# Two blocks of a pair in one operation over 1024 columns: ReLU, squares and low parts

### What does this kernel compute?

```python
x = conv(x, softmax(weight))      # causal, 7 taps, one weight row for each of 8 groups of 24 channels
h = np.maximum(x @ w_in1, 0.0)    # x: 16384 tokens x 192; w_in1: 192 x 2048
x = (h * h) @ w_out1              # w_out1: 2048 x 192
h = x @ w_in2
g = np.where(h > 0, h, np.exp(np.minimum(h, 0)) - 1)
out = g @ w_out2
```

### What does the change do?

The buffers of a pair's two blocks now lie side by side in one tensor of 128 x 2 x 512, in SBUF and in PSUM. In the first MLP, ReLU and both squares are one operation each over both blocks, and in both MLPs the low parts are one subtraction over both. The semaphores rise by 2 in one step. The ELU's own operations and all matmuls keep their size and number.

```diff
-        relu = [sb(f"relu{s}", [P, N]) for s in range(4)]
-        act32 = [sb(f"act32_{s}", [P, N]) for s in range(4)]
-        act_hi = [sb(f"act_hi{s}", [P, N], F32R) for s in range(4)]
-        act_lo = [sb(f"act_lo{s}", [P, N], F32R) for s in range(4)]
+        relu = [sb(f"relu{s}", [P, 2, N]) for s in range(2)]
+        act32 = [sb(f"act32_{s}", [P, 2, N]) for s in range(2)]
+        act_hi = [sb(f"act_hi{s}", [P, 2, N], F32R) for s in range(2)]
+        act_lo = [sb(f"act_lo{s}", [P, 2, N], F32R) for s in range(2)]
...
-        bank_h = [psum(f"bank_h{s}") for s in range(4)]
+        bank_h = [psum(f"bank_h{s}", (P, 2, N)) for s in range(2)]
...
             def relu_pair(b, h, q, between):
                 rounds = relus_before(b, h) + 2 * q
                 act.wait_ge(h_ready, pairs_before(b, h) + q + 1)
-                for t in range(2):
-                    s = 2 * (q % 2) + t
-                    act.activation(relu[s][:, :], bank_h[s][:, :], ACT.Relu).then_inc(relu_done, 1)
+                s = q % 2
+                act.activation(relu[s][:, :, :], bank_h[s][:, :, :], ACT.Relu).then_inc(relu_done, 2)
                 reuse(b, h, q)
-                for t in range(2):
-                    s = 2 * (q % 2) + t
-                    act.wait_ge(relu_done, rounds + t + 1)
-                    act.activation(act_hi[s][:, :], relu[s][:, :], ACT.Square).then_inc(hi_ready, 1)
+                act.wait_ge(relu_done, rounds + 2)
+                act.activation(act_hi[s][:, :, :], relu[s][:, :, :], ACT.Square).then_inc(hi_ready, 2)
                 between(0)
                 between(1)
-                for t in range(2):
-                    s = 2 * (q % 2) + t
-                    act.activation(act32[s][:, :], relu[s][:, :], ACT.Square).then_inc(square_done, 1)
+                act.activation(act32[s][:, :, :], relu[s][:, :, :], ACT.Square).then_inc(square_done, 2)
...
-            def lo_part(b, h, q, t):
-                s = 2 * (q % 2) + t
-                if t == 0 and not (isinstance(b, int) and b == 0 and h == 0 and q < 2):
+            def lo_part(b, h, q):
+                s = q % 2
+                if not (isinstance(b, int) and b == 0 and h == 0 and q < 2):
 
                     dve.wait_ge(lo_read, pairs_before(b, h) + q - 1)
-                dve.wait_ge(hi_ready, STEPS * (2 * b + h) + 2 * q + t + 1)
-                dve.tensor_tensor(act_lo[s][:, :], act32[s][:, :], act_hi[s][:, :].bitcast(F32), ALU.subtract)\
-                   .then_inc(lo_ready, 1)
+                dve.wait_ge(hi_ready, STEPS * (2 * b + h) + 2 * q + 2)
+                dve.tensor_tensor(act_lo[s][:, :, :], act32[s][:, :, :], act_hi[s][:, :, :].bitcast(F32), ALU.subtract)\
+                   .then_inc(lo_ready, 2)
...
                         if kind[h] == 0:
                             bank_sums(b, kind, h, q)
-                            for t in range(2):
-                                dve.wait_ge(square_done, relus_before(b, h) + 2 * q + t + 1)
-                                lo_part(b, h, q, t)
+                            dve.wait_ge(square_done, relus_before(b, h) + 2 * q + 2)
+                            lo_part(b, h, q)
                         else:
                             for t in range(2):
                                 elu(b, h, q, t)
                             bank_sums(b, kind, h, q)
-                            for t in range(2):
-                                lo_part(b, h, q, t)
+                            lo_part(b, h, q)
```

More of the change, by code:

```diff
@@ L44, in sb, with psum @@
             return ctx.enter_context(nc.sbuf_tensor(name, shape, dt))
-        def psum(name):
-            return ctx.enter_context(nc.psum_tensor(name, [P, N], F32))
+        def psum(name, shape=(P, N)):
+            return ctx.enter_context(nc.psum_tensor(name, list(shape), F32))
         def sem(name):
@@ L306, in up @@
                     for t, rows in enumerate(ROWS):
-                        done = pe.matmul(bank_h[2 * (q % 2) + t][:, :], weights[m][rows, i, cols],
+                        done = pe.matmul(bank_h[q % 2][:, t, :], weights[m][rows, i, cols],
                                          mov[h][rows, part, :], start=n == 0, stop=n == len(products) - 1)
@@ L314, in product @@
                     for t, rows in enumerate(ROWS):
-                        done = pe.matmul(bank_h[2 * q + t][:, :], weights[0][rows, i, q * P:(q + 1) * P],
+                        done = pe.matmul(bank_h[q][:, t, :], weights[0][rows, i, q * P:(q + 1) * P],
                                          mov[0][rows, part, :], start=start, stop=stop)
@@ L322, in first_ups @@
                     for t, rows in enumerate(ROWS):
-                        pe.matmul(bank_h[2 + t][:, 0:2 * P], up_hi[0][rows, 0, 0:P], up_hi[0][rows, 1, 0:2 * P],
+                        pe.matmul(bank_h[1][:, t, 0:2 * P], up_hi[0][rows, 0, 0:P], up_hi[0][rows, 1, 0:2 * P],
                                   start=True, stop=True)
@@ L357, in hi_products @@
                 def hi_products(t, columns, banks):
-                    f, s = q + PAIRS * t, 2 * (q % 2) + t
+                    f = q + PAIRS * t
                     for n, cols in enumerate(columns):
                         for rows, bank in zip(ROWS, banks):
-                            done = pe.matmul(bank[:, :], down[kind[h]][rows, f, cols], act_hi[s][rows, :],
+                            done = pe.matmul(bank[:, :], down[kind[h]][rows, f, cols], act_hi[q % 2][rows, t, :],
                                              start=first and t == 0 and n == 0, stop=False)
@@ L379, in lo_products @@
             def lo_products(kind, h, q, t, cols, banks):
-                f, s = q + PAIRS * t, 2 * (q % 2) + t
+                f = q + PAIRS * t
                 for rows, bank in zip(ROWS, banks):
-                    done = pe.matmul(bank[:, :], down[kind[h]][rows, f, cols], act_lo[s][rows, :],
+                    done = pe.matmul(bank[:, :], down[kind[h]][rows, f, cols], act_lo[q % 2][rows, t, :],
                                      start=False, stop=q == PAIRS - 1 and t == 1)
@@ L517, in elu_pair @@
                 for t in range(2):
-                    act.activation(expo[t][:, :], bank_h[2 * (q % 2) + t][:, :], ACT.Exp).then_inc(exp_done, 1)
+                    act.activation(expo[t][:, :], bank_h[q % 2][:, t, :], ACT.Exp).then_inc(exp_done, 1)
                 reuse(b, h, q)
                 for t in range(2):
-                    s = 2 * (q % 2) + t
                     act.wait_ge(elu_done, rounds + t + 1)
-                    act.copy(act_hi[s][:, :], act32[s][:, :]).then_inc(hi_ready, 1)
+                    act.copy(act_hi[q % 2][:, t, :], act32[q % 2][:, t, :]).then_inc(hi_ready, 1)
                     between(t)
@@ L644, in out_sum @@
                 add_b_lo(half, out_b)
-            def lo_part(b, h, q, t):
-                s = 2 * (q % 2) + t
-                if t == 0 and not (isinstance(b, int) and b == 0 and h == 0 and q < 2):
+            def lo_part(b, h, q):
+                s = q % 2
+                if not (isinstance(b, int) and b == 0 and h == 0 and q < 2):
                     dve.wait_ge(lo_read, pairs_before(b, h) + q - 1)
-                dve.wait_ge(hi_ready, STEPS * (2 * b + h) + 2 * q + t + 1)
-                dve.tensor_tensor(act_lo[s][:, :], act32[s][:, :], act_hi[s][:, :].bitcast(F32), ALU.subtract)\
-                   .then_inc(lo_ready, 1)
+                dve.wait_ge(hi_ready, STEPS * (2 * b + h) + 2 * q + 2)
+                dve.tensor_tensor(act_lo[s][:, :, :], act32[s][:, :, :], act_hi[s][:, :, :].bitcast(F32), ALU.subtract)\
+                   .then_inc(lo_ready, 2)
             def elu(b, h, q, t):
-                s, rounds = 2 * (q % 2) + t, elus_before(b, h) + 2 * q + t
+                s, rounds = q % 2, elus_before(b, h) + 2 * q + t
                 dve.wait_ge(exp_done, rounds + 1)
@@ L659, in elu @@
                 dve.wait_ge(neg_done, rounds + 1)
-                dve.tensor_tensor(act32[s][:, :], bank_h[s][:, :], expo[t][:, :], ALU.max).then_inc(elu_done, 1)
+                dve.tensor_tensor(act32[s][:, t, :], bank_h[s][:, t, :], expo[t][:, :], ALU.max).then_inc(elu_done, 1)
             def split_mid(q, first, half, tile, parity, to):
```

### What did one profiled run look like?

How to read it: one execution, slowest core, us unless ns; L and a number is a source line. 1 busy time by engine, 2 the same in 40 slices (tenths; PEclk the granted TensorE clock), 3 DMA queues, 4 the chain that set the end, 5 groups by cost and what they waited for, 6 DMA issues and landing times.

```text
span 2242.1 us, 51934 instructions
## 1 busy us (share of the span) xinstructions
PE 2219.2 (99%) x19504; PEld 1861.0 (83%) x19504; DVE 1743.1 (78%) x2907; ACT 1543.8 (69%) x2829; POOL 48.7 (2%) x35
## 2 busy tenths in 40 slices
PE   7999999999999999999999999999999999999999
PEld 6899988888888888888888888888888888888887
DVE  8878787777777787877778777777778787787878
ACT  5767667776677766676766777667776677766675
POOL 5300000000000000000000000000000000000000
PEclk9999999999999999999999999999999999999999
DMA  4111011110111101111101111011110111110101
GB/s 132 47 42 30 24 36 40 31 30 26 33 40 31 30 27 37 36 31 40 30 24 36 40 31 30 26 33 40 31 30 26 35 38 31 40 30 24 36 21 29
DMA packets 80727, 78.85 MB, mean 35 GB/s; under 512 B 5056, under 2 KB 70592, under 8 KB 80704
## 3 DMA queue, kind: packets, MB, share of 16 engines
q1 hardware_dynamic: 80128, 78.15, 13.4%
q10 hardware_dynamic: 576, 0.39, 0.1%
HBM read 24.26 MB, written 12.58 MB: 16 GB/s over the span
## 4 chain that ended last, share of the span: by engine, by line
PE 97%; DVE 1%; ACT 0%; issue 0%; DMA 0%; ACTq 0%; DVEq 0%
PE bank_h L307 46%; PE bank_a L361 21%; PE bank_b L382 10%; PE bank_a L382 10%; PE bank_b L361 10%; DVE act_lo L652 0%; DVE conv_b L596 0%; PE bank_h L315 0%; ACT act_hi L507 0%; DMA x_cols<-in_x_dram 0%; DVE conv_b L607 0%; ACT relu L502 0%; ACT act L512 0%; DMA mov_b<-mov_b 0%; DVE conv_a L596 0%
## 5 line engine op out<-in xcount | busy, mean ns | idle before, releaser
L652 DVE TENSOR_TENSOR act_lo<-act,act_hi 128x512 fp32r<-128x512 f32 x1024 | 688.8, 696 | 240.5 <-ACT act L512 219.8
L361 PE MATMUL bank_a<-act_hi,down 64*128 64x512 f32 x4096 | 627.8, 388 | 1.6 <-ACT act_hi L507 1.6
L523 ACT CAST act_hi<-act 128x512 fp32r<-128x512 f32 x512 | 319.9, 625 | 343.5 <-DVE act L660 343.4
L361 PEld LDWEIGHTS bank_a<-act_hi,down 64*128 64x128 f32 x4096 | 388.7, 184 | 81.1 <-ACT act_hi L523 7.7
L502 ACT ACTIVATE relu<-bank_h 128x512 f32<-128x512 f32 x512 | 278.0, 595 | 192.3 <-PE bank_h L307 189.5
L382 PE MATMUL bank_a<-act_lo,down 64*128 64x512 f32 x2048 | 403.0, 387 | 4.3 <-DVE act_lo L652 4.3
L382 PE MATMUL bank_b<-act_lo,down 64*128 64x512 f32 x2048 | 402.6, 386 | 0.0
L361 PE MATMUL bank_b<-act_hi,down 64*128 64x512 f32 x2048 | 391.9, 386 | 0.0
L660 DVE TENSOR_TENSOR act<-bank_h,expo 128x512 f32<-128x512 f32 x512 | 354.1, 692 | 17.5
L518 ACT ACTIVATE expo<-bank_h 128x512 f32<-128x512 f32 x512 | 277.5, 594 | 76.0 <-PE bank_h L307 75.5
L307 PE MATMUL bank_h<-mov_a,up_hi 64*128 64x512 f32 x2040 | 316.2, 386 | 2.0 <-DVE mov_b L612 2.0
(11 more groups left out here) (70 smaller groups left out, 1719.7 us busy)
## 6 DMA issues: line engine op xcount, KB each, us to landing
mov_s<-mov_a SPq DMA_DIRECT2D x126, 256.0 KB, 3.4
x_cols<-in_x_dram SPq DMA_DIRECT2D x32, 536.0 KB, 4.1
mov_b<-mov_b SPq DMA_DIRECT2D x32, 256.0 KB, 4.3
out_dram<-sum_a SPq DMA_DIRECT2D x32, 256.0 KB, 2.7
out_dram<-out_b SPq DMA_DIRECT2D x32, 128.0 KB, 2.4
raw_down<-in_moe_w_out_dram SPq DMA_DIRECT2D x16, 192.0 KB, 3.0
raw_up<-in_moe_w_in_dram SPq DMA_DIRECT2D x16, 128.0 KB, 2.9
raw_up<-in_moe_w_in_dram SPq DMA_DIRECT2D x16, 64.0 KB, 2.8
```

The lines of the kernel that those rows point to most:

```text
L361: done = pe.matmul(bank[:, :], down[kind[h]][rows, f, cols], act_hi[s][rows, :], start=first and t == 0 and n == 0, stop=False)
L523: act.copy(act_hi[s][:, :], act32[s][:, :]).then_inc(hi_ready, 1)
L652: dve.tensor_tensor(act_lo[s][:, :], act32[s][:, :], act_hi[s][:, :].bitcast(F32), ALU.subtract)\
```

### How long did it take before?

| what | value |
| --- | --- |
| time, median of 3 runs | 2243.52 us (2241.92 to 2243.55) |
| the profiled execution: time, span | 2243.9 us, 2242.1 us |
| TensorE (PE) busy | 2219.2 us (99%) |
| VectorE (DVE) busy, instructions | 1743.1 us (78%), 2907 |
| ScalarE (ACT) busy, instructions | 1543.8 us (69%), 2829 |
| low parts, L652, 1024 of 128x512 | 688.8 us, 696 ns each |
| ReLU, L502, 512 of 128x512 | 278.0 us, 595 ns each |
| square to the high part, L507, 512 | 294.9 us, 632 ns each |
| square in full, L512, 512 | 295.1 us, 630 ns each |
| mean granted TensorE clock | 0.997 of full speed |

### Did it help?

New time over old: 1.0127, so slower.

The changed kernel takes 2271.1 us (median of 4 runs, 2270.66 to 2273.01) against 2243.14 us before (median of 4 runs here, 2241.92 to 2243.55): a ratio of 1.0127, with a 95% interval of 1.0114 to 1.0139. It is 28 us slower, where 2243 us in a range of 2239 to 2247 was forecast.

What follows compares the result with a forecast made beforehand. TensorE was taken to bound the kernel, so only its waits at the start and end could change: minus 2 to plus 2 us around 2243.5, no change. Predicted 2243 us, range 2239 to 2247.

Steps and rivals of the forecast that it cites:

- TensorE sets the time, and its work is untouched: From 430 to 2210 us TensorE is busy for all 1780.00 us; its matmuls' number, order and operand sizes stay.
- The ReLU steps have slack: In a ReLU pair, 2.8 us of slack are left for the joined square and 3.7 us for the low parts.
- The slack of the low parts: Low parts have 3.7 us of slack in a ReLU step, about 2 us less at a half's end, still enough.
- What VectorE saves is off the path: VectorE's saving, an estimated 0.05 to 0.1 us a pair, does not shorten the kernel.
- The terms for the start and the end: First half: up to 2 us gained, against 0.6 us at the start and some 0.5 us at waits; end: 0.5 us lost.
- The way to the other side: First half: joined low part comes later still, clock falls after each wait, about 5 us, 2248.5 us; chance of slower 0.06.

### Why was the prediction wrong?

**The main cause.** In the ELU halves, the joined low part can't start until ScalarE has cast the second block, and VectorE, whose operations run in the program's order in every timeline here, stands idle 0.76 us in seven of a half's eight steps. Its step with an extra operation grows from 4.10 to 4.71 us, past TensorE's 4.31 us. It falls behind three times in each ELU half, the next ELUs and their casts come late, and TensorE waits for them: some 0.77 us in each of the loop's 30 ELU halves (23 us) and 3.9 us in the last tile. The weight loads waited 44.8 us in all for that cast, against 7.7 us before. Giving the ELU two subtractions again, with all the rest of the change kept, took 2243.26 us against 2243.39 before. Adding to the old kernel only the wait for the second block's cast took 2292.01 us. Moving the subtractions for the next tile's input into the idle time, with everything joined, took 2247.21 us.

**TensorE sets the time, and its work is untouched.** Right. It ran as many matmuls, at the same mean clock.

**The ReLU steps have slack.** Right. The joined square comes 2.8 us before it is read, the joined low part 3.3 us. All joined operations of the ReLU kind together cost nothing that the times show: the 2243.26 us above are 1.0002 of the kernel before, with an interval of 0.9992 to 1.0011. The traces put their cost at under 2 us, all of it in the first tiles.

**The slack of the low parts: the step that failed.** The prediction read 3.7 us of slack from a ReLU step, took off 2 us for the end of a half, and let that stand for both kinds. No ELU step was looked at, although there the low part is the only thing that the change joins. It also asked only when TensorE needs the low part. What counted was what VectorE has to do next: the following ELU stands behind the low part in the same queue, and TensorE needs its high part. In the ELU half of the kernel before there was one step, the third, with no slack left on that path: in the half looked at, TensorE's weight load waited there 0.25 us for the ELU's cast. The sign stood on the page, in the row of the weight loads before the high-part products: 7.7 us of waiting for the ELU's cast, in 31 waits of up to 0.3 us, about one for each ELU half. The prediction took TensorE's waits from the matmuls' rows alone, where none of them shows.

**"What VectorE saves is off the path."** The sign was wrong in the ELU half. A joined low part took 1.23 us instead of the 1.47 us from the start of the first subtraction to the end of the second, 0.24 us less. But it starts 0.84 us later, 1.45 instead of 0.61 us after the start of the second block's ELU: 0.76 us of idle time stand where the two operations had overlapped by 0.08 us. The difference is the 0.6 us by which each step grew. VectorE's busy time fell by 39.8 us in all while the kernel got slower.

**The terms for the start and the end.** The prediction allowed 0.5 us at the end for the joined low part. The last tile lost 3.9 us, by the same mechanism as the loop; with the ELU's low parts as two subtractions it took 34.46 and 32.46 us a half, as before. For the first half the prediction set up to 2 us of gain against some 1 us of loss. The matmuls' waits for low parts did fall there, from 4.3 to 1.7 us, but their wait for the second block's input rose from 2.0 to 5.4 us. The sum was a small loss. TensorE's mean clock from 10 to 30 us was 0.91 in two traces and 1.00 in the other four; between traces of like clock the first half ended 1.3 to 1.4 us later with the ReLUs joined (65.8 against 64.5 us, and 64.0 against 62.6), and the next interval took 0.4 us more (35.0 against 34.6). Together this lies within the plus or minus 2 us that the prediction had allowed.

**The way to the other side.** The prediction named one way to a slower kernel, at 2248.5 us: in the first half the joined low part would come later still, and the clock would fall after each wait. That didn't happen. The low parts were waited for less, as said, and TensorE's mean granted clock from 30 to 64 us was 0.90 before and after, and from 10 to 30 us 0.91 before and after.

The Trainium skill, "Perfetto Trace Analysis", section "Optimizing Scalar/DVE Operations", says that grouping into larger operations can help where the engine is saturated, and that where ScalarE or VectorE aren't saturated but cause bubbles on another engine, breaking up instructions may let work be completed sooner. This case agrees with the second part, in both directions: VectorE was busy 78%, joining its ELU subtraction cost 28 us, and splitting it brought them back. The same page, section "Identifying the Most-Contended Engine", says that the busy share of matmuls is not a good measure of how close a kernel is to the hardware's limit. The traces agree: TensorE was "busy" 99% of the span in both, and 21.9 of the 29.1 us lost were counted as busy.

### What carries over to other kernels?

Before joining two operations, ask which input arrives last, and what stands behind the joined operation in its engine's queue; a joined operation starts with its latest input, and all that follows it in order waits too. Take the period of each engine from each kind of step by itself, with its extra operations (here 4.10 of 4.31 us), and look at the weight loads' waits as well as the matmuls': a small wait that repeats once in each loop was here the sign that the slack was used up. Where a wait can't be avoided, put independent work in front of it: here that brought back 24 of the 28 us.

### What did the runs show that was not expected?

A joined operation over 1024 columns saves little: 1.23 us for VectorE's subtraction against 1.29 us for two that run back to back, and 1.03 us for ScalarE's ReLU against 1.09, though single operations of 512 columns have means of 696 and 595 ns. The two already overlap at their edges.

Three quarters of the loss are counted as busy time (21.9 of 29.1 us). The 128 waits of the weight loads for the ELU's cast came to 44.8 us (four in the ELU half looked at: 0.19, 0.51, 0.15 and 0.52 us); yet of 1780 us in the loop, 3.9 us show as idle time of the matmuls. The reason stands in TensorE's timeline after, at the second of these waits:

```profile
883.02 0.39 PE L382 MATMUL bank_a<-act_lo,down 64*128 64x512 f32 x2
883.25 0.39 PE L382 MATMUL bank_b<-act_lo,down 64*128 64x512 f32 x2
...
883.95 0.40 PE L361 MATMUL bank_b<-act_hi,down 64*128 64x512 f32 x2
884.41 0.73 PE L361 MATMUL bank_a<-act_hi,down 64*128 64x512 f32 x4
```

Undisturbed, a new pair of matmuls starts every 0.23 us, and the record of a pair lasts 0.39 us, so the records overlap. Behind the wait the next pair starts 0.46 us after the last, 0.23 us late, and only 0.06 us of that are free of a record.

With the wait for the second cast, VectorE's idle time was 0.86 us in front of two subtractions and 0.76 us in front of one joined subtraction. No row shows why.
